# A windowed attention kernel whose scores are merged to 192 columns a group before the softmax

## The diff under test

The scores of a block now stand in two halves of 64 columns, one after the other, and a predicated copy on VectorE puts the earlier block's score over the own block's wherever a 0/1 table says that the earlier key is the visible one. Maximum, shift, exponential, sum and normalisation then run on 64 columns a block, 192 a group. GpSimd no longer adds the two halves; it spreads the 192 normalised columns to 384 again by a multiplication with the 0/1 table, into a new buffer that TensorE transposes. The matmul with the mask stays only at the first block of a sequence (128 columns instead of 384, in one group of three). q and k have three buffers instead of two, v has three instead of four, and the order of their loads changes with them. At the start TensorE waits for six of GpSimd's constants, no longer for all of them; VectorE waits for all.

```diff
-H_LAG, S_LAG, N_LAG, T_LAG, PV_LAG, O_LAG = 1, 2, 3, 4, 5, 6
+S_LAG, N_LAG, E_LAG, T_LAG, PV_LAG, O_LAG = 1, 2, 3, 4, 5, 6
+ER = 3
+QR = 3
+VR = 3
...
             def load_qk(i):
-                par = i % 2
-                if i >= 2:
-                    sp.wait_ge(qk_done, GPS * (i - 1))
+                par = i % QR
+                if i >= QR:
+                    sp.wait_ge(qk_done, GPS * (i - QR + 1))
...
             def load_v(i):
-                n = i % KT
-                if i >= KT:
-                    sp.wait_ge(pv_done, GPS * (i - KT + 1))
+                n = i % VR
+                if i >= VR:
+                    sp.wait_ge(pv_done, GPS * (i - VR + 1))
...
             load_v(1)
+            load_qk(2)
             sp.dma_start(gain[:], gains).then_inc(gain_in, 16)
-            load_v(2)
             for i in range(SEQS):
+                if i + QR < SEQS:
+                    load_qk(i + QR)
                 if i + 2 < SEQS:
-                    load_qk(i + 2)
-                if i + 3 < SEQS:
-                    load_v(i + 3)
+                    load_v(i + 2)
...
             for g in range(TAIL):
-                if 0 <= g - H_LAG < GROUPS:
-                    n = g - H_LAG
-                    v = probs[n % PR][:].rearrange("p (u c) -> p u c", u=GU)
-                    pool.wait_ge(exp_done, n + 1)
-                    if n >= 2:
-                        pool.wait_ge(summed, n - 1)
-                    nc.gpsimd.tensor_tensor(half_sum[n % 2][:, :, 0:WIN], v[:, :, 0:WIN], v[:, :, WIN:P],
-                                            ALU.add).then_inc(halved, 1)
+                if 0 <= g - E_LAG < GROUPS:
+                    n = g - E_LAG
+                    pool.wait_ge(scaled, n + 1)
+                    if n >= ER:
+                        pool.wait_ge(tr_done, n - ER + 1)
+                    nc.gpsimd.tensor_tensor(wide[n % ER][:], probs[n % PR][:, :, 0:WIN].unsqueeze(2).broadcast_to(
+                        [P, GU, 2, WIN]), valid[:, n % GPS % 2:n % GPS % 2 + GU, :, :], ALU.mult).then_inc(widened, 1)
                 if 0 <= g - N_LAG < GROUPS:
                     n = g - N_LAG
-                    v = probs[n % PR][:].rearrange("p (u c) -> p u c", u=GU)
+                    v = probs[n % PR][:, :, 0:WIN]
                     pool.wait_ge(inverted, n + 1)
-                    nc.gpsimd.tensor_tensor(v, v, sums[:, n % PR, :].unsqueeze(2).broadcast_to([P, GU, P]),
+                    nc.gpsimd.tensor_tensor(v, v, sums[:, n % PR, :].unsqueeze(2).broadcast_to([P, GU, WIN]),
                                             ALU.mult).then_inc(scaled, 1)
...
                     if g == 0:
-                        pe.wait_ge(consts, CONSTS)
+                        pe.wait_ge(consts, 6)
                     if g >= 2:
                         pe.wait_ge(shifted, g - 1)
-                    pe.matmul(s_ps[g % 2][:, 0:GW], ident_bf[:],
-                              mask[:, g % GPS:g % GPS + GU, :].rearrange("p u c -> p (u c)"),
-                              start=True, stop=False)
+                    if first == 0:
+                        pe.matmul(s_ps[g % 2][:, 0:P], ident_bf[:], first_mask[:], start=True, stop=False)
...
                         mm = pe.matmul(s_ps[g % 2][:, u * P:(u + 1) * P], q_diag[par][:, b, :],
-                                       keys, start=False, stop=u == GU - 1)
+                                       keys, start=b > 0, stop=True)
...
-                    pe.wait_ge(scaled, n + 1)
+                    pe.wait_ge(widened, n + 1)
...
                         mm = pe.transpose(pt_ps[n % 2][:, u * P:(u + 1) * P],
-                                          probs[n % PR][:, u * P:(u + 1) * P], ident[:])
+                                          wide[n % ER][:, u, :, :].rearrange("p s c -> p (s c)"), ident[:])
...
                     act.wait_ge(shifted, g + 1)
-                    v = probs[g % PR][:]
+                    v = probs[g % PR][:, :, 0:WIN]
                     nc.scalar.activation(v, v, ACT.Exp, scale=SCALE).then_inc(exp_done, 1)
...
                     dve.wait_ge(qk_done, g + 1)
-                    s_view = s_ps[g % 2][:, 0:GW].rearrange("p (u c) -> p u c", u=GU)
+                    s_view = s_ps[g % 2][:, 0:GW].rearrange("p (u s c) -> p u s c", u=GU, s=2)
+                    merged = s_view[:, :, 0, :]
                     peak = neg_max[:, g % PR, :]
-                    nc.vector.tensor_reduce(peak, s_view, AX_X, ALU.max, negate=True).then_inc(maxed, 1)
+                    nc.vector.copy_predicated(merged, valid[:, g % GPS % 2:g % GPS % 2 + GU, 1, :].bitcast(
+                        mybir.dt.uint32), s_view[:, :, 1, :]).then_inc(picked, 1)
                 if 0 <= g - S_LAG < GROUPS:
                     n = g - S_LAG
                     total = sums[:, n % PR, :]
-                    dve.wait_ge(halved, n + 1)
-                    nc.vector.tensor_reduce(total, half_sum[n % 2][:], AX_X, ALU.add).then_inc(summed, 1)
+                    dve.wait_ge(exp_done, n + 1)
+                    nc.vector.tensor_reduce(total, probs[n % PR][:], AX_X, ALU.add).then_inc(summed, 1)
                 if g < GROUPS:
-                    dve.wait_ge(maxed, g + 1)
-                    nc.vector.tensor_tensor(probs[g % PR][:].rearrange("p (u c) -> p u c", u=GU), s_view,
-                                            peak.unsqueeze(2).broadcast_to([P, GU, P]), ALU.add).then_inc(shifted, 1)
+                    dve.wait_ge(picked, g + 1)
+                    nc.vector.tensor_reduce(peak, merged, AX_X, ALU.max, negate=True).then_inc(maxed, 1)
                 if 0 <= g - S_LAG < GROUPS:
                     dve.wait_ge(summed, g - S_LAG + 1)
                     nc.vector.reciprocal(total, total).then_inc(inverted, 1)
+                if g < GROUPS:
+                    dve.wait_ge(maxed, g + 1)
+                    nc.vector.tensor_tensor(probs[g % PR][:, :, 0:WIN], merged,
+                                            peak.unsqueeze(2).broadcast_to([P, GU, WIN]), ALU.add).then_inc(shifted, 1)
```

More of the change, by code:

```diff
@@ L49 @@
 MASKED = -1e9 / SCALE
-CONSTS = 16
+CONSTS = 20
 SEQS = KT * BATCH
@@ L144, in build @@
         at = h_at
-        q_diag, k_sb, v_odd, v_even, probs, probsT, half_sum = [], [], [], [], [], [], []
-        for n in range(2):
+        q_diag, k_sb, v_odd, v_even, probs, probsT, wide = [], [], [], [], [], [], []
+        for n in range(QR):
             t, at = place(f"q_diag{n}", [P, NBLK, P], F32, at)
@@ L150, in build @@
             k_sb.append(t)
+        for n in range(2):
             t, at = place(f"probsT{n}", [P, GW], F32, at)
             probsT.append(t)
-            t, at = place(f"half_sum{n}", [P, GU, WIN + 1], F32, at)
-            half_sum.append(t)
-        for n in range(KT):
+        for n in range(VR):
             t, at = place(f"v_odd{n}", [P, NBLK // 2, P], F32, at)
@@ L160, in build @@
         for n in range(PR):
-            t, at = place(f"probs{n}", [P, GW], F32, at)
+            t, at = place(f"probs{n}", [P, GU, WIN + 1], F32, at)
             probs.append(t)
-        mask, at = place("mask", [P, 5, P], BF16, at)
+        for n in range(ER):
+            t, at = place(f"wide{n}", [P, GU, 2, WIN], F32, at)
+            wide.append(t)
+        valid, at = place("valid", [P, 4, 2, WIN], F32, at)
+        first_mask, at = place("first_mask", [P, P], BF16, at)
         ident_bf, at = place("ident_bf", [P, P], BF16, at)
@@ L175, in build @@
         gain_in = sem("gain_in")
-        qk_in = [sem("qk_in0"), sem("qk_in1")]
-        v_in = [sem(f"v_in{n}") for n in range(KT)]
+        qk_in = [sem(f"qk_in{n}") for n in range(QR)]
+        v_in = [sem(f"v_in{n}") for n in range(VR)]
         qk_done = sem("qk_done")
@@ L181, in build @@
         exp_done = sem("exp_done")
-        halved = sem("halved")
+        picked = sem("picked")
         summed = sem("summed")
@@ L185, in build @@
         scaled = sem("scaled")
+        widened = sem("widened")
         tr_done = sem("tr_done")
@@ L388, in _ @@
         def _(pool):
-            nc.gpsimd.memset(ones[:], 1.0).then_inc(consts, 1)
-            nc.gpsimd.memset(mask[:], 0.0).then_inc(consts, 1)
             nc.gpsimd.memset(ident[:], 0.0).then_inc(consts, 1)
-            pool.wait_ge(consts, 3)
+            nc.gpsimd.memset(valid[:], 1.0).then_inc(consts, 1)
+            nc.gpsimd.memset(first_mask[:, 0:WIN], 0.0).then_inc(consts, 1)
+            nc.gpsimd.memset(first_mask[:, WIN:P], MASKED).then_inc(consts, 1)
+            pool.wait_ge(consts, 1)
             nc.gpsimd.affine_select(out=ident[:], in_=ident[:], compare_op=ALU.not_equal, fill=1.0, base=0,
                                     pattern=[[-1, P]], channel_multiplier=1).then_inc(consts, 1)
-            pool.wait_ge(consts, 4)
+            pool.wait_ge(consts, 5)
             nc.gpsimd.tensor_copy(ident_bf[:], ident[:]).then_inc(consts, 1)
[L398 to L404, removed]
+            step = 6
```

(32 more changed lines are left out.)

## The computation

```python
# q, k, v: (4, 8, 576, 64) f32
scores = (1 / sqrt(64)) * q @ k.transpose(0, 1, 3, 2)
rel = pos[:, None] - pos[None, :]
scores = where((rel >= 0) & (rel < 64), scores, -1e9)
attn = exp(scores - max(scores)); attn = attn / (sum(attn) + 1e-9)
x = (attn @ v), heads joined, (2304, 512)
# layer 1: x / rms * gain, then (silu(x @ w_gate) * (x @ w_val)) @ w_out, width 1536
# layer 2: (relu(x @ w_in) ** 2) @ w_down, width 2048
```

## The kernel as it stood

| what | before |
|---|---|
| median of three runs | 923.61 us (922.74 to 924.09) |
| the profiled execution, its time | 920.94 us |
| the profiled execution, its span | 918.9 us |
| PE (TensorE matmul) busy in the span | 895.9 us, 97% |
| PE busy, 15 to 30 us / 30 to 60 us / 60 to 90 us | 15.00 / 26.90 / 26.93 us |
| DVE (VectorE) busy in the same stretches | 10.88 / 21.93 / 18.38 us |
| ACT (ScalarE) busy in the same stretches | 11.94 / 25.31 / 25.41 us |
| POOL (GpSimd) busy in the same stretches | 11.29 / 23.30 / 22.20 us |
| share of the DMA engines in the same stretches | 0.69 / 0.84 / 0.67 |
| granted clock of TensorE, all stretches | 1.00 |

### Profiler output for the unedited kernel

The page is one execution under the profiler, slowest core; times in us unless marked ns, Lnnn a source line. Parts: engine busy times, 40 slices in busy tenths (PEclk is TensorE's granted clock), DMA queues, the critical chain, the costliest instruction groups (busy, mean ns, idle before and its releaser), DMA issues.

```text
span 918.9 us, 14833 instructions
## 1 busy us (share of the span) xinstructions
PE 895.9 (97%) x5388; PEld 884.8 (96%) x5388; DVE 611.4 (67%) x811; ACT 492.1 (54%) x872; POOL 580.5 (63%) x563
## 2 busy tenths in 40 slices
PE   6998999999999999999999999999999999999998
PEld 6988989999999999999999999999999999999998
DVE  5675876776876776877776767767467676477222
ACT  4798666464556464455554455545355444455332
POOL 6687648977447996537876538674378563486432
PEclk9999999999999999999999999999999999999999
DMA  7876312122222221222221122212232222420122
GB/s 215 205 214 168 96 31 79 53 69 58 70 75 75 64 69 52 60 79 70 73 84 52 58 81 69 70 59 68 95 119 70 63 61 66 148 77 18 58 68 93
DMA packets 105943, 76.98 MB, mean 84 GB/s; under 512 B 24464, under 2 KB 88976, under 8 KB 105872
## 3 DMA queue, kind: packets, MB, share of 16 engines
q1 hardware_dynamic: 105872, 76.05, 28.4%
HBM read 71.31 MB, written 4.72 MB: 83 GB/s over the span
## 4 chain that ended last, share of the span: by engine, by line
PE 82%; POOL 9%; issue 3%; DVE 2%; ACT 2%; DMA 1%; SPq 0%; POOLq 0%; ACTq 0%; DVEq 0%
PE bank L610 25%; PE bank L612 25%; PE bank L611 25%; PE bank L564 2%; PE bank L587 2%; POOL h L483 1%; POOL sq L522 1%; POOL h L494 1%; PE bank L573 1%; POOL w_raw L431 1%; POOL probs L459 1%; POOL w_raw L427 1%; ACT w_hi L808 1%; DMA q_diag<-in_qT 1%; PE bank L555 1%
## 5 line engine op out<-in xcount | busy, mean ns | idle before, releaser
L610 PE MATMUL bank<-xc_hi,w_hi 128*128 128x384 f32 x844 | 283.9, 336 | 2.0 <-ACT acts L808 1.0
L612 PE MATMUL bank<-xc_hi,w_lo 128*128 128x384 f32 x844 | 282.1, 334 | 0.0
L611 PE MATMUL bank<-xc_lo,w_hi 128*128 128x384 f32 x844 | 282.0, 334 | 0.0
L610 PE MATMUL bank<-hs_hi,d_hi 128*128 128x384 f32 x672 | 225.3, 335 | 1.9 <-POOL d_lo L501 1.9
L612 PE MATMUL bank<-hs_hi,d_lo 128*128 128x384 f32 x672 | 224.6, 334 | 0.0
L611 PE MATMUL bank<-hs_lo,d_hi 128*128 128x384 f32 x672 | 224.5, 334 | 0.0
L501 POOL TENSOR_TENSOR d_lo<-d_raw,d_hi 128x512 fp32r<-128x512 f32 x84 | 127.1, 1513 | 146.0 <-ACT d_hi L808 146.0
L1206 DVE TENSOR_TENSOR hs_lo<-h,hs_hi 128x768 fp32r<-128x768 f32 x84 | 85.5, 1018 | 126.3 <-ACT hs_hi L808 126.1
L610 PEld LDWEIGHTS bank<-xc_hi,w_hi 128*128 128x128 f32 x844 | 158.4, 188 | 5.9 <-DVE vb L1255 1.5
L611 PEld LDWEIGHTS bank<-xc_lo,w_hi 128*128 128x128 f32 x844 | 158.5, 188 | 0.0
L612 PEld LDWEIGHTS bank<-xc_hi,w_lo 128*128 128x128 f32 x844 | 158.4, 188 | 0.0
(11 more groups left out here) (90 smaller groups left out, 1276.9 us busy)
## 6 DMA issues: line engine op xcount, KB each, us to landing
d_raw<-in_w_down SPq DMA_DIRECT2D x48, 256.0 KB, 2.6
w_raw<-in_w_gate SPq DMA_DIRECT2D x36, 256.0 KB, 2.8
w_raw<-in_w_val SPq DMA_DIRECT2D x72, 128.0 KB, 2.7
d_raw<-in_w_out SPq DMA_DIRECT2D x36, 256.0 KB, 2.6
w_raw<-in_w_in SPq DMA_DIRECT2D x24, 256.0 KB, 2.7
w_raw<-in_w_in SPq DMA_DIRECT2D x48, 128.0 KB, 2.6
k_sb<-in_kT SPq DMA_DIRECT2D x16, 288.0 KB, 4.1
q_diag<-in_qT SPq DMA_DIRECT2D x32, 144.0 KB, 4.2
```

Of the source, the lines that this page charges most:

```text
L610: pe.matmul(ps, w_h, v_h, start=first, stop=False, skip_group_check=joined)
L611: pe.matmul(ps, w_h, v_l, start=False, stop=False, skip_group_check=joined)
L612: return pe.matmul(ps, w_l, v_h, start=False, stop=last, skip_group_check=joined)
```

## On the chip

The kernel now needs 1.4% less time.

The changed kernel takes 909.88 us (909.56 to 910.03, four runs), beside 923.17 us (921.81 to 924.09) for the kernel before: a ratio of 0.9857, with a 95% interval of 0.984 to 0.9874, or 13.3 us less. The profiled execution took 909.82 us with a span of 907.9 us at a granted clock of 1.00, so the two traces differ by 11.0 us of span; the profiled execution of before, at 920.94 us, was faster than all the timed ones. Some executions of these kernels ran at a mean granted clock of 0.998 or 0.996 instead of 1.00 and mostly took 1 to 4 us longer, so a median also depends on how many of them it holds.

A forecast was written before the change was run, and what follows sets the result against it. TensorE was taken to bound most of the attention; about 4.5 us from the mask matmul, 1.5 us from the third buffer and perhaps some tenths at the start made about 6 us, from 923.6 to 917.5 us, range 912.5 to 923 us.

The forecast's parts named there:

- TensorE sets the pace, and the mask is 0.15 us of a slot: Most of the attention: TensorE's matmuls bound a 1.88 us slot, and cutting the mask matmul saves about 0.15 us a slot.
- the 7.2 us that the prediction had counted at most: Attention, mask matmul cut: at most 48 x 0.15 = 7.2 us saved, of which about 4.5 us was counted.
- GpSimd gains nothing, since it swaps 1.48 us a group for 1.48 us: GpSimd in the attention: 600 ns addition and 880 ns product become two products, 1.48 us a group as before.
- the prediction let GpSimd keep the pace: Attention slots where GpSimd also adds the squares for the norm: it goes on setting the pace there.
- the third buffer for q and k gives 1.5 us: Loads of q and k in the attention: a load can start one sequence earlier, counted as 1.5 us saved.
- the start gives some tenths, since TensorE waits for fewer constants: Kernel start: TensorE waits for fewer constants, which may save some tenths of a us.
- VectorE stays below a slot: VectorE in the attention: two 384-column operations near 550 ns become three of 192 columns, sum about the same, below a slot.
- The feared copy of 1.0 us: Predicated copy on VectorE, unpriced: at 1.0 us, VectorE needs 2.2 us a group, giving about 932 us.
- the feed-forward layers hand the gain on: Feed-forward layers after the attention: bound by TensorE, they take on whatever the attention saves.

## Review

### Why the prediction was wrong

The direction was right, the size was not: 6 us were forecast, 917.5 us, and 13.3 us were measured, 909.9 us. The mechanism was incomplete, and the missing part is the largest.

**The main cause.** The kernel before had two limits side by side in the steady slots of the attention: TensorE's own work with the mask matmul (1.83 us), and a loop through the order of work on ScalarE and GpSimd, 3.70 us for two slots or 1.85 us a slot. The loop runs from the transposes over ScalarE's copies and the exponential to GpSimd's addition of the halves, and through the normalisation queued behind that addition to the transposes two slots later. The change takes away both, and behind them a third limit, the wait for q and k. With the mask reduced alone, the kernel before went only from 922.0 to 920.1 us; with three buffers as well it still took 920.1 us. With the normalisation put ahead of the addition in GpSimd's queue on top of that, and no operation shorter or fewer, it took 912.6 us (these three kernels leave the window out of most scores and otherwise do the work of before). So a limit of order hid behind the mask, and it is about half of the whole: 7.5 us between these medians, or 5.6 us between the two traces, where the whole change is worth 13.3 and 11.0 us. The changed kernel breaks the loop because the exponential's sum now goes straight to VectorE and no addition on GpSimd stands in front of a group that is ready; between 8 and 110 us its trace lists no wait of the transposes' matmuls for GpSimd, where the trace of before has 5.7 us. The old order was not put back into the changed kernel itself.

**That TensorE sets the pace, and the mask is 0.15 us of a slot.** The size was right: a slot fell from 1.85 to 1.70 us between groups 8 and 17, and with the full mask put back in the changed kernel it was 1.83 us. The conclusion was not. PE was busy with next to no gap before, and so it seemed that its work alone counted, but the same rows would look so with a second limit of equal length beside it. The mask taken out alone left the slot at 1.87 us. The Trainium skill's page "Perfetto Trace Analysis", section "Identifying the Most-Contended Engine", says to optimise the engine of highest occupancy first, and to judge TensorE by its weight loads and its use of peak. Here too it was TensorE, with weight loads busy for 14.71 of the 15 us from 15 to 30 us. Cutting the mask there alone gave 1.9 us of the 7.2 us that the prediction had counted at most, since the next limit lay beside it.

**That GpSimd gains nothing, since it swaps 1.48 us a group for 1.48 us.** This is the step that failed. The work even grew, to 1.56 us, but the durations were the wrong measure: before its additions GpSimd had stood idle for 32.5 us in all, waiting for the exponential, and everything queued after them was held back. Swapping the addition and the normalisation, with the small mask and three buffers in place, showed it: GpSimd's work stayed at 1.5 us a group, and the time fell from 920.1 to 912.6 us. The row with those 32.5 us was read and priced only by its duration. In the stretch of the squares and weight copies (groups 18 to 33) and of the norm (33 to 41), where the prediction let GpSimd keep the pace, 3.2 and 2.1 us were gained.

**That the third buffer for q and k gives 1.5 us.** At the one wait for q that the trace of before shows, it gave 1.7 us. In the timed runs it gave more: in the changed kernel with the full mask, going back to the old buffers cost 5.5 us (912.78 to 918.26 us), or 3.2 us between executions at full clock. In the traces the wait grows as the other limits fall, since the pipeline then asks for q and k earlier: the group that waits took 3.50 us in before, 4.16 us with the order swapped, and 4.41 us with the merged softmax and two buffers. On the kernel before with the small mask, the medians with two and three buffers were alike (920.11 and 920.14 us); at full clock they were 919.9 and 918.4 us.

**That the start gives some tenths, since TensorE waits for fewer constants.** Right for that term: the first matmul starts at 5.86 us instead of 6.59 us, 0.73 us earlier. Up to group 8 the changed kernel had gained 1.8 us. In before, TensorE's first transposes waited 1.01 us for GpSimd, and groups 5 and 6 (counted from 0) came 2.26 and 2.01 us after the groups ahead of them; in the changed kernel it is 1.44 and 1.45 us.

**That VectorE stays below a slot.** Right for the steady slots of 1.67 us: the predicated copy took 359 ns, and VectorE's five operations take 0.36 + 0.35 + 0.35 + 0.17 + 0.36 = 1.59 us. The feared copy of 1.0 us did not come.

**That the feed-forward layers hand the gain on.** Right: 10.7 us of the 11.0 us between the two traces stand already where they take over (122.63 against 111.96 us).

**What stays open.** The traces differ by 11.0 us and the medians by 13.3 us. The profiled execution of before, 920.94 us, lies 2.2 us below the median of its four timed ones, and in 23 later executions the kernel before took 922.00 us, 12.1 us above the changed one. The clock is part of the rest: of these 23, nine ran at a mean granted clock of 0.998 and took 922.2 to 925.0 us, while the fourteen at 1.00 took 920.4 to 922.8 us. Among executions at 0.999 or 1.00 the medians fall from 921.8 (before) to 919.9 (small mask), 918.4 (three buffers as well), 912.6 (order swapped as well) and 909.9 us (the changed kernel), so the swap is 5.8 of 11.9 us. In the one kernel whose trace shows such a fall of the clock, before with the order swapped alone, it came after a wait for q of 2.16 us, and the slot took 1.55 us more than in before; that it is so in the other kernels is not shown. The 2.7 us between the reordered kernel (912.6 us) and the changed one (909.9 us) fit the exponential of 365 instead of 525 ns where ScalarE sets the pace with the squares; this was read from the chain and not run by itself.

### What to carry to other kernels

In a pipeline of several engines, price a change not only by the work that it adds to an engine but by what its queue puts ahead of what: an instruction that waits holds back ready work behind it, and a long idle time before an instruction, with busy followers, is the sign. Where the busiest engine has no gaps, still add up the loop through the other engines and divide by the slots that it spans; if it comes to the same time, a cut on the busy engine alone gives little (here 1.9 us of 7). When several limits have almost the same length, expect a part to be worth less alone than behind the others.

### What the runs showed of the hardware

- A predicated copy of 128 x 192 within one PSUM bank, by a 0/1 table in SBUF, took 359 ns on VectorE; a shift of the same width from PSUM to SBUF took 358 ns, a reduction 348 ns. The predicate cost nothing that shows here.
- On GpSimd a product of 384 columns took 1022 ns where the second operand was a full table, and 880 ns where it was one value a block. Both had a broadcast operand.
- The same swap of two instructions in GpSimd's queue was worth 7.5 us between medians in one kernel (5.8 us at full clock) and 1.3 us (about 4 us at full clock) in another that differed in the mask matmul and the buffers.
- In one trace TensorE's granted clock fell to half, the 1.2 GHz level, from 42.1 to 45.5 us, after TensorE had waited 2.16 us for q and had then worked for about 1 us; six score matmuls took 1.28 instead of 0.67 us, and the slot took 3.38 instead of 1.83 us. Waits of 1.50 us (kernel before) and 2.42 us (merged softmax with full mask and two buffers) at the same place left the clock at 1.00 in their traces.
